# Spatial bias as a two-row matmul, the first own term straight from the first tiles, and another order of the transposes

## What was changed

The bias is loaded as one row into two partitions instead of being broadcast to 128, split in four small VectorE steps into a high row and a low row, and added by a matmul of a [2, 128] tile of ones with the [2, 384] bias rows into the bank of each `SP` product. The vector add and `spatial_taken` go. The separate loads of the first tile for the own term go: the own term reads `kin[0]` and `rin[0]`, which are scaled in place only after it. `own_term(0)` and `own_select(0)` move from slot 2 to slot 0. `X2T` transposes of the first group stand at steps 0, 1, 2 instead of 0, 2, 3, and those of the last group one `U` product earlier.

```diff
-        bias = sb("bias", [P, S])
+        bias_hl = sb("bias_hl", [2, S], F32R)
+        ones_r = sb("ones_r", [2, P], F32R)
...
-        def own_buffer(tiles, i):
-
-            return tiles[i % 4 if i else 3]
...
# ff_steps
-                for g, at_x2t, at_v, at_u in ((0, (0, 2, 3), 5, 6), (1, (7, 8, 9), 10, 11), (2, (12, 13, 14), 15, None)):
-                    if m in at_x2t:
-                        yield "X2T", g, at_x2t.index(m)
+                for g, at_x2t, at_v, at_u in ((0, 0, 5, 6), (1, 7, 10, 11), (2, 12, 15, None)):
+                    if at_x2t <= m < at_x2t + TG:
+                        yield "X2T", g, m - at_x2t
...
             for d in range(ND):
                 yield "U", NG - 2, d
-                if d:
-                    yield "X2T", NG - 1, d - 1
+                if d < TG:
+                    yield "X2T", NG - 1, d
...
# sync
             load_k(0)
             load_r(0)
+            sp.dma_start(ucol[:, :], u).then_inc(u_loaded, 16)
             load_w(0)
             sp.dma_start(msk[:, :], masks).then_inc(consts_loaded, 16)
-            sp.dma_start(kin[3][:, :, :], kT[0, :, :, 0:P]).then_inc(own_k_loaded, 16)
-            sp.dma_start(ucol[:, :], u).then_inc(u_loaded, 16)
-            sp.dma_start(rin[3][:, :, :], rT[0, :, :, 0:P]).then_inc(own_r_loaded, 16)
...
-                if i == 3:
-                    sp.wait_ge(own_done, 1)
...
             sp.wait_ge(x_ready, NT)
-            sp.dma_start(bias[:, :], b_sp).then_inc(bias_loaded, 16)
+            for row in range(2):
+                sp.dma_start(bias[row:row + 1, :], b_sp).then_inc(bias_step, 16)
...
# gpsimd, k_left(i, n)
+                if i == n == 0:
+                    pool.wait_ge(uk_ready, 1)
...
# vector, r_right(i, n)
+                if i == n == 0:
+                    dve.wait_ge(own_done, 1)
...
# vector, own_select(i)
                 if i == 0:
-                    dve.wait_ge(low_placed, N_LOW - 1)
+                    dve.wait_ge(near_zeroed, 2)
+                    dve.wait_ge(consts_loaded, 48)
...
# vector; bias_split(0..3) follow h1_lo of the first four F1 after the scan's last
+            def bias_split(part):
+
+                if part == 0:
+                    dve.wait_ge(bias_step, 32)
+                    ve.memset(ones[:, :], 1.0).then_inc(bias_step, 1)
+                    ve.tensor_copy(bias_hi[:, :], bias[:, :]).then_inc(bias_step, 1)
+                elif part == 1:
+                    dve.wait_ge(bias_step, 34)
+                    ve.tensor_copy(ones_r[:, :], ones[:, :]).then_inc(bias_step, 1)
+                elif part == 2:
+                    ve.tensor_tensor(bias_hl[:, :], bias[:, :], bias_hi[:, :].bitcast(F32),
+                                     ALU.subtract).then_inc(bias_step, 1)
+                else:
+                    dve.wait_ge(bias_step, 36)
+                    ve.tensor_copy(bias_hl[0:1, :], bias_hi[0:1, :].bitcast(F32)).then_inc(bias_step, 1)
...
# vector, out_steps, step "SP"
-                ve.tensor_tensor(gf[m % 2][:, :], b_f1[m % 2][:, 0:GT], bias[:, j % 2 * GT:(j % 2 + 1) * GT],
-                                 ALU.add).then_inc(spatial_taken, 1)
-                if m:
-                    gated_lo(m - 1)
-                dve.wait_ge(spatial_taken, m + 1)
-                ve.tensor_tensor(gf[m % 2][:, :], gf[m % 2][:, :], uT[:, a, j * GT:(j + 1) * GT],
+                ve.tensor_tensor(gf[m % 2][:, :], b_f1[m % 2][:, 0:GT], uT[:, a, j * GT:(j + 1) * GT],
                                  ALU.mult).then_inc(gated_ready, 1)
+                dve.wait_ge(gated_hi_ready, m + 1)
+                ve.tensor_tensor(gT[j % 2][1][:, a, :], gf[m % 2][:, :], gT[j % 2][0][:, a, :].bitcast(F32),
+                                 ALU.subtract).then_inc(gated_lo_ready, 1)
...
# tensor, slots_of_scan
-                    if k == 2:
+                    if k == 0:
                         own_term(0)
...
# tensor, out_steps, step "SP"
                     if m >= 2:
-                        te.wait_ge(spatial_taken, m - 1)
+                        te.wait_ge(gated_ready, m - 1)
                     o = b_f1[m % 2][:, 0:GT]
+                    te.matmul(o, ones_r[:, :], bias_hl[:, tg * GT:(tg + 1) * GT], start=True, stop=False)
...
                         mm = split_product(o, vns[b][0][:, vs], vns[b][1][:, vs], wsps[0][:, w], wsps[1][:, w],
-                                           c == 0, c == CH - 1)
+                                           False, c == CH - 1)
```

More of the change, by code:

```diff
@@ L119, in rwkv_moe_kernel @@
         vn = place("vn", [P, NT, DH])
+        bias_at = at[0]
         uT = place("uT", [P, ND, B * S])
@@ L128, in rwkv_moe_kernel @@
         ff_end = at[0]
+        bias = nc.alloc_sbuf_tensor_at("bias", [2, S], F32, offset=bias_at)
+        bias_hi = nc.alloc_sbuf_tensor_at("bias_hi", [2, S], F32R, offset=bias_at + 4 * S)
+        ones = nc.alloc_sbuf_tensor_at("ones", [2, P], F32, offset=bias_at + 8 * S)
         at[0] = ff_tokens
@@ L219, in rwkv_moe_kernel @@
         u_loaded = sem("u_loaded")
-        own_k_loaded = sem("own_k_loaded")
-        own_r_loaded = sem("own_r_loaded")
         w_in_sbuf = [sem(f"w_in_sbuf{q}") for q in range(4)]
@@ L283, in rwkv_moe_kernel @@
         vn_lo_ready = sem("vn_lo_ready")
-        bias_loaded = sem("bias_loaded")
+        bias_step = sem("bias_step")
         spatial_done = sem("spatial_done")
-        spatial_taken = sem("spatial_taken")
         gated_ready = sem("gated_ready")
@@ L623, in own_k @@
             def own_k(i):
+                k_loaded(act, i)
                 if i == 0:
-                    act.wait_ge(own_k_loaded, 16)
                     act.wait_ge(u_loaded, 16)
                 else:
-                    k_loaded(act, i)
                     act.wait_ge(own_done, i)
                 for a in range(NPR):
-                    last = sc.activation(uk[:, a, :], own_buffer(kin, i)[:, a, :], ACT.Identity, scale=ucol[:, a:a + 1])
+                    last = sc.activation(uk[:, a, :], kin[i % 4][:, a, :], ACT.Identity, scale=ucol[:, a:a + 1])
                 last.then_inc(uk_ready, 1)
@@ L849, in select @@
                 c = LEVELS[n]
[L850 to L855, removed]
+                if n == 0:
                     dve.wait_ge(own_placed, i + 1)
@@ L981, in _ @@
                     r_right(s - 1, N_LOW + j)
+                if k == 0:
+                    own_select(0)
                 if s < NT:
                     select(s, j)
-                if k == 2:
-                    own_select(0)
                 if j == 3 and s + 1 < NT:
@@ L1024, in _ @@
                         norm(NT - 1)
+                    elif n - N_BESIDE - 1 < 4:
+                        bias_split(n - N_BESIDE - 1)
                 elif step == "X2":
@@ L1049, in _ @@
                     weight_lo(N_ALL - 2 + a)
[L1051 to L1058, removed]
             for step, j, a in out_steps():
@@ L1062, in _ @@
                 m = ND * j + a
+                sl = slice(a * P, (a + 1) * P)
                 if m == 0:
@@ L1068, in _ @@
                     dve.wait_ge(gated_hi_ready, m - 1)
-                ve.tensor_tensor(gf[m % 2][:, :], b_f1[m % 2][:, 0:GT], bias[:, j % 2 * GT:(j % 2 + 1) * GT],
-                                 ALU.add).then_inc(spatial_taken, 1)
-                if m:
-                    gated_lo(m - 1)
-                dve.wait_ge(spatial_taken, m + 1)
-                ve.tensor_tensor(gf[m % 2][:, :], gf[m % 2][:, :], uT[:, a, j * GT:(j + 1) * GT],
+                ve.tensor_tensor(gf[m % 2][:, :], b_f1[m % 2][:, 0:GT], uT[:, a, j * GT:(j + 1) * GT],
                                  ALU.mult).then_inc(gated_ready, 1)
+                dve.wait_ge(gated_hi_ready, m + 1)
+                ve.tensor_tensor(gT[j % 2][1][:, a, :], gf[m % 2][:, :], gT[j % 2][0][:, a, :].bitcast(F32),
+                                 ALU.subtract).then_inc(gated_lo_ready, 1)
                 if j < 2 and m < CH:
                     split_vn(CH + m)
-            gated_lo(ND * NG - 1)
         @block.tensor
@@ L1083, in own_term @@
             def own_term(i):
[L1085 to L1088, removed]
+                k_loaded(te, i)
+                r_loaded(te, i)
                 te.wait_ge(uk_ready, i + 1)
-                if i == 1:
-                    te.wait_ge(own_placed, 1)
                 if 2 <= i <= ALONE + 1:
@@ L1097, in own_term @@
                             mm = te.matmul(own_pair(i)[s0:s0 + Q, NPR * e + a, :], uk[lo:hi, a, s0:s0 + Q],
-                                           own_buffer(rin, i)[lo:hi, a, s0:s0 + Q], start=True, stop=True)
+                                           rin[i % 4][lo:hi, a, s0:s0 + Q], start=True, stop=True)
                 mm.then_inc(own_done, 1)
@@ L1314, in _ @@
             split_waits(te, N_LATE + WSC // STAGE - 1)
+            te.wait_ge(bias_step, 37)
             for step, j, a in out_steps():
@@ L1390 @@
         "w_sp": by_row_tile(np.ascontiguousarray(moe2_w_spatial.T)),
```

(2 more changed lines are left out.)

## The program it belongs to

```python
# r,k,v,w: (2, 8, 768, 48); u: (8, 48)
for t in range(S):
    cur = einsum('bhd,bhe->bhde', u[None] * kt, vt)             # the "own" term
    y[:, :, t] = einsum('bhd,bhde->bhe', rt, state + cur)
    state = wt[..., None] * state + einsum('bhd,bhe->bhde', kt, vt)
x = y as (B, S, 384)
xn = (x - mean) / sqrt(var + 1e-6) * g_ln
x = x + maximum(xn @ w_ch1, 0) @ w_ch2                          # 384 -> 1536 -> 384
h = maximum(x @ w_in, 0)                                        # 384 -> 1024
u, v = h[..., :512], h[..., 512:]
v_n = (v - mean) / sqrt(var + 1e-6)
v_s = einsum('ts,bsd->btd', w_spatial, v_n) + b_spatial[None, :, None]
out = (u * v_s) @ w_out                                         # 512 -> 384
```

## Baseline

| | before |
|---|---|
| median of 3 runs | 418.59 us |
| profiled execution, its own time | 418.59 us |
| its span in the trace | 416.8 us |
| mean granted TensorE clock | 0.978 |
| TensorE (PE) busy | 393.5 us, 94% |
| VectorE (DVE) busy | 227.0 us, 54% |
| ScalarE (ACT) busy | 147.4 us, 35% |
| GpSimd (POOL) busy | 127.5 us, 31% |

### Profiler output for the unedited kernel

How to read it: one execution, slowest core, us unless ns; L and a number is a source line. 1 busy time by engine, 2 the same in 40 slices (tenths; PEclk the granted TensorE clock), 3 DMA queues, 4 the chain that set the end, 5 groups by cost and what they waited for, 6 DMA issues and landing times.

```text
span 416.8 us, 12344 instructions
## 1 busy us (share of the span) xinstructions
PE 393.5 (94%) x5244; PEld 372.9 (89%) x5244; DVE 227.0 (54%) x503; ACT 147.4 (35%) x328; POOL 127.5 (31%) x149
## 2 busy tenths in 40 slices
PE   2679888999999999999999999999999999999997
PEld 1668777999999999999999998998999899999996
DVE  1778888757575766665743334234136876624240
ACT  2324474353523333333234342222224743222121
POOL 4466668636372323232312241001003530000000
PEclk9999975999999999999999999999999999999999
DMA  7934424504211111020000210000023200010102
GB/s 201 315 119 135 141 76 135 173 2 136 71 29 28 47 29 45 4 96 4 2 2 2 52 66 0 0 2 0 2 94 134 75 2 0 2 57 3 57 19 96
DMA packets 27751, 25.51 MB, mean 61 GB/s; under 512 B 1712, under 2 KB 24496, under 8 KB 27696
## 3 DMA queue, kind: packets, MB, share of 16 engines
q1 hardware_dynamic: 27696, 24.72, 19.3%
HBM read 22.35 MB, written 2.36 MB: 59 GB/s over the span
## 4 chain that ended last, share of the span: by engine, by line
PE 90%; issue 3%; DVE 2%; POOL 2%; SPq 1%; DMA 1%; ACT 0%; DVEq 0%; POOLq 0%
PE odd_bank L1216 11%; PE odd_bank L1218 9%; PE odd_bank L1217 9%; PE low_bank L1135 7%; PE low_bank L1217 6%; PE low_bank L1218 6%; PE low_bank L1216 6%; PE high_bank L1216 4%; PE high_bank L1218 4%; PE high_bank L1217 4%; PE bank L1218 3%; PE bank L1217 3%; PE bank L1216 3%; PE bank L1183 3%; PE bank L1179 2%
## 5 line engine op out<-in xcount | busy, mean ns | idle before, releaser
L569 POOL TENSOR_TENSOR kin<-kin,wtot 128x256 f32<-128x256 f32 x60 | 48.5, 816 | 68.1 <-PE low_bank L1135 63.1
L1135 PEld LDWEIGHTS low_bank<-rin,kin 64*64 64x64 f32 x1728 | 32.6, 146 | 20.6 <-issue 8.8
L1135 PE MATMUL low_bank<-rin,kin 64*64 64x32 f32 x1728 | 37.2, 231 | 14.0 <-DVE rin L833 5.7
L833 DVE TENSOR_TENSOR rin<-rin,wtot 128x256 f32<-128x256 f32 x60 | 36.1, 606 | 13.9 <-PE low_bank L1135 13.3
L951 DVE SCALAR_TENSOR_TENSOR h10l<-odd_bank,h10h 128x384 fp32r<-128x384 f32 x24 | 13.4, 558 | 41.6 <-ACT h10h L709 41.6
L586 POOL TENSOR_TENSOR vrstd<-vmv,half 128x1 f32<-128x1 f32 x12 | 7.7, 644 | 72.1 <-DVE vmv L1034 72.1
L567 POOL TENSOR_TENSOR kin<-kin,win 128x256 f32<-128x256 f32 x12 | 13.2, 1096 | 50.3 <-PE low_bank L1135 46.4
L879 DVE COPY_PREDICATED near<-msk,low_bank 128x256 f32<-128x256 int32 x54 | 26.9, 552 | 1.8 <-issue 1.8
L709 ACT ACTIVATE h11h<-odd_bank 128x384 fp32r<-128x384 f32 x16 | 7.9, 492 | 47.7 <-PE odd_bank L1218 47.7
L1216 PE MATMUL odd_bank<-xnT0h,ffw 128*128 128x384 f32 x66 | 24.4, 369 | 0.0
L1217 PE MATMUL odd_bank<-xnT0l,ffw 128*128 128x384 f32 x66 | 22.1, 336 | 0.0
(11 more groups left out here) (244 smaller groups left out, 1143.3 us busy)
## 6 DMA issues: line engine op xcount, KB each, us to landing
kin<-in_kT SPq DMA_DIRECT2D x13, 256.0 KB, 3.3
rin<-in_rT SPq DMA_DIRECT2D x13, 256.0 KB, 4.7
win<-in_wT SPq DMA_DIRECT2D x12, 256.0 KB, 5.0
early_stage<-in_w SPq DMA_DIRECT2D x8, 384.0 KB, 5.0
vin<-in_v SPq DMA_DIRECT2D x12, 192.0 KB, 3.1
out<-ob SPq DMA_DIRECT2D x12, 192.0 KB, 1.9
stage<-in_w SPq DMA_DIRECT2D x4, 384.0 KB, 6.0
stage<-in_w_in SPq DMA_DIRECT2D x4, 384.0 KB, 3.3
```

The lines of the kernel that those rows point to most:

```text
L569: last = gp.tensor_tensor(k, k, wr[:, :, :, None].to_broadcast([P, NPR, m, c]), ALU.mult)
L833: last = ve.tensor_tensor(r, r, wl[:, :, :, None].to_broadcast([P, NPR, m, c]), ALU.mult)
L1135: mm = te.matmul(dst[s0:s0 + Q, NPR * e + a, :], kin[i % 4][lo:hi, a, s0:s0 + Q], r[:, :, 1, :], start=True, stop=True)
```

## Forecast, written ahead of the run

The prediction took TensorE to bound the stage where the bias is used. Its terms, +2.8, about +2, +0.9 and -0.5 us, summed to +5.2 us, less 0.9 us for possibly hidden waits: 422.9 us, 80% range 418.8 to 425.8.

## On the chip

Run time went up by 2.7%.

| | before | after |
|---|---|---|
| median of 4 runs each | 418.73 us | 428.81 us (428.21 to 432.50) |
| ratio | 1 | 1.0268 (95% interval 1.0229 to 1.0306) |
| profiled execution, its own time | 418.59 us | 432.50 us |
| its span in the trace | 416.8 us | 430.7 us |
| PE / DVE busy | 393.5 / 227.0 us | 403.1 / 222.3 us |

The account below looks back on a forecast made before the run.

Parts of the forecast that it names:

- The bias stage is bound by TensorE, and the vector adds were hidden: Stage using the bias, from 345 us: TensorE sets the time; removing sixteen 0.56 us vector adds and `spatial_taken` gives nothing.
- A bias matmul costs its 0.17 us, 2.8 us in all: Same stage: one more 384-column matmul per tile, priced like its neighbours, 16 x 0.17 = +2.8 us.
- An `X2T` transpose right behind the `XT` one on the same bank waits about 2 us: Last `XT` transpose: the `X2T` beside it waits for ScalarE's copy and VectorE's subtraction, about 2 us on TensorE.
- The first `X2T` of the last group, one projection earlier, waits for the residual add: Near 320.75 us: `X2T` comes 1.6 us earlier, but its tile's residual add starts at 321.03; about +0.9 us.
- part of the two waits may be hidden: Both waits from the new transpose order: another 0.9 us taken off the +5.2 us sum.
- The new start is worth -0.5 us: Kernel start: two 256 KB loads go, but scaling of `rin` waits for the own term; third level still near 11.6 us; -0.5 us.
- The rival, a gain of 5 us through a later clock dip: First 20 us: lighter start shortens the vector chain, moves reduced-clock stretches later in the scan; 5 us and more back, 418 us.

## Looking back

### Why the prediction was right in direction and short in size

The main cause of the 10 us is the change of the matmul's row count, twice for each of the sixteen tiles of the gated stage. The bias matmul has 2 rows and stands among matmuls of 128 rows. On the kernel before with this bias alone added, the time rose from 417.8 to 427.4 us. With the same matmul padded by zeros to 128 rows, the changed kernel fell from 428.8 to 422.0 us, and the period of a tile from 3.70 to 3.29 us, against 3.12 us with no bias matmul. Point by point:

- **The bias stage is bound by TensorE, and the vector adds were hidden: right.** VectorE had 6.0 us less to do in that stage (28.84 to 22.80 us), and the stage became 9.3 us longer.
- **A bias matmul costs its 0.17 us, 2.8 us in all: this is the term that failed.** The step was "its two contraction rows should not make it cheaper than its neighbours", which looked only for a saving and priced the matmul at its neighbours' 0.17 us. It cost 0.58 us, 16 x 0.58 = 9.3 us. The extra 0.41 us belongs to the change of form: it vanishes with 128 rows (3.29 us), is the same with 64 rows (3.70 us), and is paid once when two two-row matmuls follow each other (3.88 us, only 0.18 us over the period with one). The Trainium skill, page "TensorEngine Tiling (Array Packing)", section "Key Properties", says that changing the tiling mode drains TensorE; the uneven steps of 0.27, 0.37 and 0.28 us around the bias matmul fit that, but the section gives no price and does not say that a plain matmul of fewer rows counts as such a change. The weight loads show how the time goes. Between matmuls of one row count the next weights are loaded one step (0.17 us) ahead, while the matmul before runs; at each of the two changes the load starts only with its own matmul (at 347.21 and 347.57 us in one tile), after the weight loader sat idle for 0.25 and 0.19 us. With 128 rows the load is ahead again. Why the early load stops at a change no run here shows.
- **An `X2T` transpose right behind the `XT` one on the same bank waits about 2 us: right.** The wait was 1.97 us, made of 0.89 us on ScalarE, 0.87 us on VectorE and the hand-overs.
- **The first `X2T` of the last group, one projection earlier, waits for the residual add: right.** Forecast 0.9 us, recorded 0.70 us. Taking off 0.9 us because "part of the two waits may be hidden" was wrong, a second and smaller miss: in the kernel before TensorE was busy for 252.82 of the 252.93 us from the fourth transpose of `xn` to the gated stage, so nothing could hide them. The same stretch took 256.11 us after and, with the old order put back alone, 253.02 us: the order costs 3.1 us, 2.7 us in the two recorded waits and the rest in the later starts around them. In the medians it is 3.7 us (425.1 beside 428.8 us), or 2.8 us with each taken against its own kernel before.
- **The new start is worth -0.5 us: not contradicted, and too small to be sure of.** Alone it measured -1.2 us (ratio 0.9971, 0.9942 to 1.0). The rival, a gain of 5 us through a later clock dip, did not come in the medians. One execution of the new start alone did reach the fourth transpose of `xn` 4.6 us earlier than the kernel before and took 414.1 us, but its granted clock fell earlier, not later: 0.66 already from 20 to 30 us, where the kernel before had 1.00. Why that execution was faster stays open.

The measured terms, 9.6 + 3.7 - 1.2 = 12.1 us from the runs (bias and start added alone, the order taken out), or 9.3 + 3.1 - 1.2 = 11.2 us with the first two taken from the traces, stand beside a measured 10.1 us (11.0 us against the 417.8 us of the later runs of before). They agree as well as runs that spread over 3 to 5 us allow. With 9.3 in place of 2.8 us, the forecast of 422.9 us would have been 429.4 us.

### What to carry to other kernels

Where TensorE sets the time, price an extra matmul by the steps between starts around it, not by its columns: one whose row count differs from its neighbours' cost 0.58 us here instead of 0.17 us. Pad it with zero rows to the form of its neighbours, or put such matmuls side by side so that the change is paid once (tried here with two in a row only); but even the padded form left the stage 2.8 us longer (80.7 beside 77.9 us) than the vector add that it replaced, because that add was hidden. When a transpose or a product moves one place up in TensorE's list, check who empties its bank and what that engine is doing at the new time.

### What the runs showed of the hardware

- A matmul of 2 or 64 rows among float32r matmuls of 128 rows (384 columns, granted clock 1.00) costs 0.41 us on top of its 0.17 us, the same for both row counts to 0.01 us; the second of two in a row costs 0.17-0.18 us.
- At each change of the row count the early load of weights stops: recorded starts of load and matmul coincide to 0.01 us there, and lie 0.17 us apart between matmuls of one row count in the rows read here.
- The recorded duration does not show this price well: 0.44 instead of 0.33 us for the bias matmul, and 0.45 instead of 0.33 us for the one behind it, together 0.23 us; the starts show 0.41 us.
- In the first 90 us the granted clock fell in every trace, at different places; from 110 to 400 us it was 1.00 before and after. Executions of one kernel spread over 2 to 5 us. The traces that share the order of the transposes agree to 0.1 us from the fourth transpose of `xn` to the gated stage (252.9 to 253.0 us with the old order), while that transpose itself stands anywhere from 81.4 to 88.5 us: the spread between profiled executions arises in the scan's first part.
